# Row statistics one token tile at a time, a pair of weight tiles ahead, and two normalisations next to each other

### What is the reference?

```python
def _moe2_ref(x, w_ch1, w_ch2):             # x: (2, 768, 512), w_ch1: (512, 2048)
    X = np.fft.fft(np.fft.fft(x, axis=1), axis=2)
    u = x + np.real(X)
    mu = np.mean(u, axis=-1, keepdims=True)
    var = np.mean((u - mu) ** 2, axis=-1, keepdims=True)
    un = (u - mu) / np.sqrt(var + 1e-06)
    ch = np.maximum(un @ w_ch1, 0.0) @ w_ch2
    return u + ch
```

### Which lines change?

`ln_stats` waits for the additions of its own pair of token tiles in place of all four additions. Its three calls move: the first from step 4 to the end of step 3, the others from the head of step 5 and the end of step 4 to the end and the head of step 4. `root` follows on GpSimd: its first call goes to the head of step 4, where the second call goes behind `combos34`, and the third to the head of step 5. `ln_norm` 1 and 2 stand side by side near the head of step 5; before, 2 came behind the third hidden sum. In step 5 the second hidden sum and `up_corner_lo` take the places that they have in the other steps.

```diff
--- before.py
+++ after.py
@@ -504,8 +504,8 @@
             for p in range(NP):
                 ch, j = place(p)
                 fourier = ch in (1, 2)
-                if fourier and j == 5:
-                    root(ch - 1, 1)
+                if fourier and j in (4, 5):
+                    root(ch - 1, 0 if j == 4 else 2)
                 if fourier and j == 2:
                     pool.wait_ge(elo_ready, NA * ch)
                 if p:
@@ -525,9 +525,7 @@
                 if fourier and j == 1:
                     fold_dif(ch - 1, 2)
                 if fourier and j == 4:
-                    root(ch - 1, 0)
-                if fourier and j == 5:
-                    root(ch - 1, 2)
+                    root(ch - 1, 1)
                 if p:
                     down_lo(p, 0)
                 if fourier and j == 0:
@@ -1111,7 +1109,7 @@
             def ln_stats(b, n):
 
                 t = TILES[2][n]
-                dve.wait_ge(y_added, 4 * (b + 1))
+                dve.wait_ge(y_added, 4 * b + (t + 1 if t else 4))
                 for i in range(2):
                     link(nc.vector.bn_stats(stats[:, NA * i + t, :], u[:, NC * b + NA * i + t, :]))
                     link(nc.vector.bn_aggr(mv[:, b, t, i, :], stats[:, NA * i + t, :]))
@@ -1174,18 +1172,16 @@
                 if fourier and j == 3:
                     side_lo(ch, j, 0)
                 if fourier and j == 4:
-                    ln_stats(ch - 1, 0)
+                    ln_stats(ch - 1, 1)
                 if fourier and j == 5:
-                    ln_stats(ch - 1, 2)
+                    ln_norm(ch - 1, 1)
+                    ln_norm(ch - 1, 2)
                 if fourier and j == 2:
                     side_lo(ch, j, 0)
                 hidden_lo(p, 1, h0l[:, first], snap[:, 0, :], h0h[:, first])
                 if fourier and j == 1:
                     hidden_sum(p, 2, 2, 5)
                     fold_odd(ch - 1, 1)
-                if fourier and j == 5:
-                    hidden_sum(p, 2, 2, 5)
-                    ln_norm(ch - 1, 1)
                 up_first_lo(p + 1)
                 if not (fourier and j == 2):
                     up_sum_lo(p + 1)
@@ -1198,7 +1194,7 @@
                 side_lo(ch, j, 1)
                 if fourier and j == 2:
                     up_sum_lo(p + 1)
-                if not (fourier and j in (1, 5)):
+                if not (fourier and j == 1):
                     hidden_sum(p, 2, 2, 5)
                 if fourier and j == 4:
                     ln_norm(ch - 1, 0)
@@ -1210,13 +1206,9 @@
                 if ch and j == 0:
                     add_out(ch - 1, 0)
                 hidden_lo(p, 3, h1l[:, p % 2, first], bank[6][:, 0:HALF], h1h[:, p % 2, first])
-                if fourier and j == 5:
-                    hidden_sum(p, 3, 1, 7)
-                    ln_norm(ch - 1, 2)
-                else:
+                if not (fourier and j == 5):
                     up_corner_lo(p + 1)
-                if not (fourier and j == 5):
-                    hidden_sum(p, 3, 1, 7)
+                hidden_sum(p, 3, 1, 7)
                 side_lo(ch, j, 2)
                 blocks = EMPTY != SIDE[ch].get(j, EMPTY) and SIDE[ch][j][3][0] == "b2"
                 if not blocks and not (fourier and j == 1):
@@ -1249,8 +1241,8 @@
                 if ch and j == 0:
                     for t in range(NA + 1, NC):
                         add_out(ch - 1, t)
-                if fourier and j == 4:
-                    ln_stats(ch - 1, 1)
+                if fourier and j in (3, 4):
+                    ln_stats(ch - 1, 0 if j == 3 else 2)
                 if not ahead:
                     side_lo(ch, j, 4)
                     side_lo(ch, j, 5)
```

### What does the profiler show before the change?

One profiled execution on the slowest core, in us unless ns is written; L12 is line 12 of the kernel. 1 busy time (PEld: TensorE's weight loads), 2 busy tenths in 40 slices (PEclk: granted clock), 3 DMA queues, 4 the chain that ended last, 5 costly groups with the idle time before them and its releaser, 6 DMA issues.

```text
span 561.3 us, 9227 instructions
## 1 busy us (share of the span) xinstructions
PE 556.6 (99%) x3388; PEld 497.0 (89%) x3388; DVE 368.0 (66%) x641; ACT 252.3 (45%) x507; POOL 257.2 (46%) x285
## 2 busy tenths in 40 slices
PE   8999999999999999999999999999999999999998
PEld 6989879888998999998888889988998989888996
DVE  5975867565887985467989854679763634344324
ACT  2675335545555544335554443254444433434430
POOL 3663435443667653223677542336653333233311
PEclk9999999999999999999999999999999999999999
DMA  8970303742122212012022120120222221221142
GB/s 320 408 288 2 113 0 106 187 131 73 42 76 76 75 57 75 21 57 75 20 75 76 56 76 20 56 76 19 77 76 75 76 75 57 75 76 61 34 151 112
DMA packets 31950, 50.55 MB, mean 90 GB/s; under 512 B 2714, under 2 KB 12962, under 8 KB 31906
## 3 DMA queue, kind: packets, MB, share of 16 engines
q1 hardware_dynamic: 31312, 48.12, 26.0%
q0 software_dynamic: 448, 1.71, 1.0%
q10 hardware_dynamic: 146, 0.13, 0.1%
HBM read 45.24 MB, written 3.15 MB: 86 GB/s over the span
## 4 chain that ended last, share of the span: by engine, by line
PE 92%; DVE 4%; DMA 1%; SPq 1%; issue 1%; ACT 0%
PE banks L1279 15%; PE banks L1280 15%; PE banks L1278 15%; PE banks L1558 12%; PE banks L1560 12%; PE banks L1561 12%; PE banks L1351 2%; PE banks L1302 2%; PE banks L1339 2%; DMA qTs<-qT_dram 1%; PE banks L1327 1%; PE banks L1395 1%; PE banks L1415 1%; PE banks L1376 1%; DVE sums L825 1%; PE banks L1290 1%
## 5 line engine op out<-in xcount | busy, mean ns | idle before, releaser
L412 POOL TENSOR_TENSOR w2l<-raw,w2h 128x512 fp32r<-128x512 f32 x56 | 73.9, 1321 | 140.4 <-ACT w2h L550 140.4
L1560 PE MATMUL banks<-tl,ah 128*128 128x384 f32 x392 | 132.2, 337 | 0.0
L1558 PE MATMUL banks<-th,al 128*128 128x384 f32 x392 | 131.9, 336 | 0.4 <-DVE tl L825 0.2
L1561 PE MATMUL banks<-th,ah 128*128 128x384 f32 x392 | 132.0, 337 | 0.0
L550 ACT ACTIVATE snap<-banks 128x384 f32<-128x384 f32 x84 | 41.1, 489 | 124.9 <-PE banks L1561 124.9
L825 DVE TENSOR_TENSOR al<-raw,ah 128x512 fp32r<-128x512 f32 (+1 forms) x112 | 88.8, 812 | 4.9 <-ACT ah L550 3.7
L1154 DVE TENSOR_TENSOR snap<-banks,snap 128x384 f32<-128x384 f32 x84 | 46.3, 551 | 59.7 <-PE banks L1561 59.6
L1558 PEld LDWEIGHTS banks<-th,al 128*128 128x128 f32 x392 | 73.6, 188 | 8.2 <-issue 1.0
L1560 PEld LDWEIGHTS banks<-tl,ah 128*128 128x128 f32 x392 | 73.5, 188 | 6.1
L1561 PEld LDWEIGHTS banks<-th,ah 128*128 128x128 f32 x392 | 73.6, 188 | 0.0
L412 POOL TENSOR_TENSOR raw<-raw 128x256 f32<-128x256 f32 x84 | 69.7, 845 | 2.2
(11 more groups left out here) (187 smaller groups left out, 909.3 us busy)
## 6 DMA issues: line engine op xcount, KB each, us to landing
raw<-w1b_dram SPq DMA_DIRECT2D x16, 512.0 KB, 3.3
raw<-w2b_dram SPq DMA_DIRECT2D x32, 256.0 KB, 3.1
raw<-w2a_dram SPq DMA_DIRECT2D x24, 256.0 KB, 2.9
kTs<-kT_dram SPq DMA_DIRECT2D x8, 384.0 KB, 8.5
qTs<-qT_dram SPq DMA_DIRECT2D x8, 384.0 KB, 9.2
vns<-vn_dram SPq DMA_DIRECT2D x8, 384.0 KB, 8.8
kns<-kn_dram SPq DMA_DIRECT2D x8, 384.0 KB, 9.5
raw<-w1a_dram SPq DMA_DIRECT2D x6, 512.0 KB, 3.5
```

The costliest lines, as they stand in the source:

```text
L412: return nc.gpsimd.tensor_tensor(o, i0, i1, ALU.subtract)
L1558: mm(o[:, 0:HALF], al[:, a, cols], th[b][:, t, k, :], start=start and k == 0, stop=False, skip_group_check=True)
L1560: mm(o[:, 0:HALF], ah[:, a, cols], tl[b][:, t, k, :], start=False, stop=False, skip_group_check=True)
L1561: last = mm(o[:, 0:HALF], ah[:, a, cols], th[b][:, t, k, :], start=False, stop=(k == 1), skip_group_check=True)
```

### What were the times without the change?

| | before |
|---|---|
| time, median of 3 runs | 563.18 us (563.14 to 564.33) |
| span of the profiled execution | 561.3 us |
| TensorE matmul busy | 556.6 us, 99% |
| TensorE weight load busy | 497.0 us, 89% |
| VectorE busy | 368.0 us, 66% |
| ScalarE busy | 252.3 us, 45% |
| GpSimd busy | 257.2 us, 46% |
| chain that ended last, by engine | PE 92%, DVE 4%, DMA 1%, SPq 1%, issue 1%, ACT 0% |

### What was expected?

The prediction took TensorE to bound the kernel where the change acts. It summed to 0.2 us less, 0.6 us at the very most, of 563, and forecast 563.0 us, range 562.3 to 564.1.

### What happened to the run time?

Change in run time: +0.3%.

| | before | after |
|---|---|---|
| time, median | 563.18 us (562.46 to 564.33, 7 runs) | 564.72 us (564.44 to 564.88, 7 runs) |
| ratio to before, 95% interval | | 1.003, [1.0021, 1.0039] |
| span of the profiled execution | 561.3 us | 562.9 us |

The account below looks back on a forecast made before the run.

Parts of the forecast that it names:

- TensorE bounds, and a nearly full VectorE costs nothing while matmuls cover everything: Chunks 1 and 2: matmuls cover 18.94 of 19.00 us and all of 18.00 us; TensorE rarely waits for VectorE.
- The price: Steps 3 and 4: statistics push one hidden sum some 0.3 us; GpSimd's `w2l` ends near 255.7 us, 1.6 us ahead.
- The strongest way to the other side: Both chunks: GpSimd's wait delays combinations and `w2l`, TensorE stands about 1 us each, 565.2 us; slower by over 0.2%: 0.08.
- The gain of 0.2 us for the block sums: Chunk 1: third normalisation, 1.38 us, leaves the front of the block sums; transposes' 0.22 us delay goes; 0.6 us at most.
- the one before the next step: At 285.17 us the next step starts 0.35 us late, for `tl`; this should mostly stay.

### Why was the prediction wrong?

The prediction said 563.0 us (562.3 to 564.1), no change, with a chance of 0.08 of slower by over 0.2%. The kernel took 564.72 us, 0.3% more. The main cause: in step 5 the change puts four normalisation instructions and two low parts of the next weights (`al`) on VectorE ahead of the second hidden sum, for which TensorE's block product `S4` waits, and beside GpSimd's work on the weights these instructions take longer than the rows of before would have it. From the first sum to the second VectorE takes 2.69 us longer than before, the sum had 1.67 us to spare, and TensorE stands 1.07 us longer in each of the two Fourier chunks. With the sum alone put back ahead of `al` the kernel took 562.82 us; with one of the two normalisations taken out from in front of it, 563.28 us; with the order of after and most of GpSimd's weight work in step 5 left out, 562.91 us.

- **TensorE bounds, and a nearly full VectorE costs nothing while matmuls cover everything.** Right for the kernel before. Wrong as an assurance: 18.94 of 19.00 us covered says that no due time was missed, not by how much each was met. The spare time of each sum ahead of its product was in the trace and I did not put it into the sum.
- **The price: one hidden sum of step 4 pushed by 0.3 us, GpSimd's weights late but in time.** The named prices held, and they were the wrong ones. GpSimd's `w2l` was ready 1.9 us ahead of its matmuls (forecast 1.6), and in step 4 the second hidden sum was still 0.69 us ahead of its product. With statistics and roots ahead and step 5 as before the kernel took 563.16 us. The step that failed is that the price list left out step 5: of its new order only the gains were counted, the statistics that left and the normalisation that left the place in front of the block sums; that both normalisations and `al` now stand in front of the second hidden sum had no price at all.
- **The durations.** A sum made from the rows of before would have come out too low as well. Statistics of 2.98 us left (from 269.93 to 272.91 us), two pairs of normalisation instructions and `al` came. With the rows of step 5 itself, 1.50 and 1.38 us for a pair, 0.55 for the low part of the hidden tile (`h0l`) and 1.02 for `al`, the second sum would have begun near 274.4 us on the clock of before (269.93 and 4.45 us), and ended about 0.7 us ahead of `S4`. VectorE took 3.74 us for the four, and `h0l` and `al` took another 0.54 us each: 1.9 us in all over those rows, and without that there would have been no hole.
- **Why they took longer.** The moved instructions landed beside GpSimd's weight combinations. With that GpSimd work cut to one column, the rest left out, the same order took 562.91 us, with 1.92 us for the four; the same cut gave the kernel before nothing (562.97 us). By the Trainium skill, page "SBUF — State Buffer", section "Who interferes with whom", a VectorE instruction with two SBUF inputs contends with a GpSimd instruction that reads SBUF, and `tensor_scalar` can in a two-port mode. The trace agrees in who is hit: `h0l` and `al`, with two SBUF inputs, and the normalisation stretch, while the hidden sum, with one input in PSUM, stays at 0.54 to 0.56 us and the row statistics at 0.69 us with GpSimd at work. No run here shows which mode the normalisation runs in. The ends of the instructions look like waiting for a whole GpSimd instruction and not like running slower (last section); no run was made to tell the two apart.
- **The strongest way to the other side: GpSimd's wait makes the weights late, 1 us of standing in each chunk, 565.2 us.** The measured 564.72 us is near this number by luck, for the mechanism was another: the weights were in time, and with that wait taken off GpSimd's head of step 4 the kernel took 565.29 us.
- **The gain of 0.2 us for the block sums.** It did not come. The late start before the transposes went from 0.22 to 0.17 us and moved to the next group of transposes; the one before the next step, which the prediction put at 0.35 us, stayed at 0.34 us, as forecast. Even without the holes (562.82, 563.16 and 562.91 us in three versions) no version is faster than before by more than its interval. The narrower wait of the statistics alone gave 563.09 us: in the kernel before all additions were done at 249.01 us, and the first statistics start at 252.22 us.

### What carries over to other kernels?

When an engine that feeds the busiest one is reordered, write down for each of its results when the consumer needs it and how far ahead it was, and re-add the whole list up to each; a bound engine that shows no gap says nothing on how close the others are. Put the result that is waited for first, and work that only the next step needs behind it. When VectorE work moves to a place beside a working GpSimd, price it by rows with GpSimd at work, not by the shortest row: here the same four instructions took 1.92 or 3.74 us.

### What did the runs show of the hardware that was not expected?

- The same 128x512 normalisation takes 0.53 to 0.55 us with GpSimd's weight work left out and up to 1.51 us beside it; over the whole kernel VectorE's busy time rose from 368.0 to 372.7 us with the same 641 instructions. GpSimd pays as well: its first two combinations of step 5 took 0.91 and 0.81 us in after and 0.74 us each before.
- The stretched instructions end at a fixed distance behind a GpSimd instruction. In after the second, third and fourth normalisation of chunk 1 end at 270.90, 271.78 and 273.21 us, GpSimd's instructions at 270.61, 271.50 and 272.93: 0.28 or 0.29 us each time. The barest case is in the kernel before, an addition on 128x2 elements (`veps`) that takes 0.17 us with GpSimd idle:

```profile
271.69 1.28 POOL L412 TENSOR_TENSOR w2l<-raw,w2h 128x512 fp32r<-128x512 f32 x1
271.82 1.18 DVE L1118 TENSOR_SCALAR veps<-mv 128x2 f32<-128x2 f32 x1
```

It ends at 273.00 us, 0.03 us behind `w2l`. An instruction of two elements a row can hardly be slowed to 1.18 us by sharing; it looks held until the other one ends. This is read from the traces, not tested.

- TensorE stood for 1.07 us beyond the usual spacing without a change in the granted clock. In the version with the normalisations together and the statistics as before it stood for 2.73 us in one chunk and 2.72 in the other, and both times the clock fell to 1.2 GHz behind the hole (0.50 in the window from 279 to 282 us). It fell only after work had resumed: in chunk 1 matmuls started again at 277.70 us, from 277.98 us on 0.17 to 0.18 us apart, as usual, and the spacing of 0.42 to 0.43 us began at 278.86 us. The two holes make 5.45 us, and the span of that version is 8.0 us longer (569.3 against 561.3 us); the other 2.5 us or so fall in the stretches at the lower clock, where matmuls start further apart. By the Trainium skill, page "TensorE: Matmul & The Clock Gate", section "What's actually happening", the array's clock is gated to half when TensorE has been idle; the trace agrees in that the half clock (0.50) came behind the standing, though not while TensorE stood.
